# The runtime bounds check on the three table words of an expert turn

### Which function is being tuned?

```python
def reference(...):
    attn_out = _attn_ref(q, k, v, n_sink, window)      # (4, 8, 768, 64): sinks and a window of 128
    x = attn_out.transpose(0, 2, 1, 3).reshape(3072, 512)
    x = _moe_ref(x, w_in, w_out)                        # h = x @ w_in; (h * cos(h)) @ w_out, d_ff 2048
    return _moe2_ref(x, ...)

def _moe2_ref(x, modality_id, w_gate, modality_bias, w1, w2):
    logits = x @ w_gate + modality_bias[modality_id]
    e_idx = np.argmax(logits, axis=1)
    ...
    for e in range(E):                                  # 8 experts, w1[e] 512x1024, w2[e] 1024x512
        mask = e_idx == e
        if not mask.any():
            continue
        h = np.maximum(x[mask] @ w1[e], 0.0)
        out[mask] = gate_w[mask, None] * (h @ w2[e])
    return out
```

### Which lines change?

The function `turn_of` gives the load a reason to leave the runtime bounds check out; this argument goes away, so that the builder adds its own check of each word against `min_val` and `max_val`. The function is called for turn 0 and for each turn of the loop, on TensorE, ScalarE and VectorE.

```diff
         def turn_of(engine, r):
 
             _, values = nc.values_load_multi_w_load_instructions(
                 table[0:1, 4 * r + T_START:4 * r + T_WHOLE + 1] if isinstance(r, int) else table[0:1, bass.ds(4 * r + T_START, 3)],
-                engines=[engine], min_val=0, max_val=MAXT,
-                skip_runtime_bounds_check_because="sums of tile counts made on the chip, which add up to MAXT at most")
+                engines=[engine], min_val=0, max_val=MAXT)
             return values
```

### What did one profiled run look like?

How to read it: one execution, slowest core, us unless ns; L and a number is a source line. 1 busy time by engine, 2 the same in 40 slices (tenths; PEclk the granted TensorE clock), 3 DMA queues, 4 the chain that set the end, 5 groups by cost and what they waited for, 6 DMA issues and landing times.

```text
span 1056.6 us, 18441 instructions
## 1 busy us (share of the span) xinstructions
PE 1045.6 (99%) x5854; PEld 900.3 (85%) x5855; DVE 680.2 (64%) x1507; ACT 468.8 (44%) x975; POOL 284.3 (27%) x374
## 2 busy tenths in 40 slices
PE   8999999999999999999999999999999999999997
PEld 8999999888888888888888887888988998899996
DVE  7899999866687568748757867976852222622223
ACT  6888888755433343333334335335442222521222
POOL 6888888501000000000000000431332232322222
PEclk9999999999999999999999999999999999999999
DMA  6677788525220010002002000002372101311100
GB/s 198 203 217 213 203 252 261 184 82 161 80 80 1 1 60 21 1 0 80 1 1 81 1 1 37 7 23 81 122 261 79 56 31 54 109 54 60 39 20 21
DMA packets 57358, 90.71 MB, mean 86 GB/s; under 512 B 11470, under 2 KB 40526, under 8 KB 57168
## 3 DMA queue, kind: packets, MB, share of 16 engines
q1 hardware_dynamic: 50816, 75.17, 22.5%
q0 software_dynamic: 6208, 14.40, 4.2%
q10 hardware_dynamic: 272, 0.39, 0.2%
HBM read 70.86 MB, written 21.69 MB: 88 GB/s over the span
## 4 chain that ended last, share of the span: by engine, by line
PE 93%; POOL 3%; DMA 1%; issue 1%; DVE 1%; ACT 0%; POOLq 0%; SPq 0%; DVEq 0%; ACTq 0%
PE twin L1869 25%; PE bank L1919 13%; PE twin L1919 13%; PE twin L1991 12%; PE twin L2006 12%; PE bank L1791 6%; PE bank L1770 2%; PE twin L1758 2%; PE twin L1757 2%; PE bank L1798 2%; POOL k_lo L660 1%; PE bank L1957 1%; POOL qs L662 1%; PE bank L1808 1%; DMA raw_k<-k_twice 1%
## 5 line engine op out<-in xcount | busy, mean ns | idle before, releaser
L731 POOL DMA_INDIRECT list_scratch<-entry,slot_i x24 | 26.9, 1121 | 471.6 <-DVE slot_i L1491 460.4
L1869 PE MATMUL twin<-x_hi,w_hi 128*128 128x512 f32 x380 | 151.1, 398 | 0.0
L1869 PE MATMUL twin<-x_hi,w_lo 128*128 128x512 f32 x380 | 150.4, 396 | 0.0
L1869 PE MATMUL twin<-x_lo,w_hi 128*128 128x512 f32 x380 | 150.3, 396 | 0.0
L1991 PE MATMUL twin<-xg_both,w_hi 128*128 128x256 f32 x768 | 140.2, 282 | 0.3 <-DVE xg_both L1517 0.2
L1617 DVE SCALAR_TENSOR_TENSOR g_lo<-twin,g_hi 128x256 fp32r<-128x256 f32 x96 | 40.8, 425 | 142.2 <-ACT g_hi L1041 142.0
L1991 PEld LDWEIGHTS twin<-xg_both,w_hi 128*128 128x128 f32 x768 | 121.8, 188 | 7.1 <-issue 1.0
L1005 ACT ACTIVATE turns<-turns 128x512 f32<-128x512 f32 x96 | 60.7, 632 | 132.0 <-DVE turns L1394 132.0
L1376 DVE CUSTOM_DVE_ANT_0 whole<-y_sb,raw 128x512 f32<-128x512 f32 x160 | 109.8, 686 | 1.9
L997 ACT ACTIVATE turns<-twin 128x512 f32<-128x512 f32 x95 | 56.6, 596 | 117.1 <-PE twin L1869 117.0
L1991 PE MATMUL twin<-xg_both,w_lo 128*128 128x256 f32 x384 | 107.2, 279 | 0.0
(11 more groups left out here) (247 smaller groups left out, 2420.7 us busy)
## 6 DMA issues: line engine op xcount, KB each, us to landing
raw<-w_expert SPq DMA_DIRECT2D x24, 512.0 KB, 5.4
raw_q<-q_twice SPq DMA_DIRECT2D x31, 384.0 KB, 3.8
raw<-w_dense SPq DMA_DIRECT2D x16, 512.0 KB, 4.6
raw_k<-k_twice SPq DMA_DIRECT2D x16, 448.0 KB, 3.9
raw_k<-k_twice SPq DMA_DIRECT2D x16, 416.0 KB, 4.7
v_sb<-v_n SPq DMA_DIRECT2D x16, 384.0 KB, 4.2
xT_scratch<-x_stage SPq DMA_DIRECT2D x16, 384.0 KB, 3.8
x_raw<-xT_scratch SPq DMA_DIRECT2D x6, 1024.0 KB, 5.4
```

Of the source, the lines that this page charges most:

```text
L1869: last = pe.matmul(hidden_bank(c, f)[:, :], a[:, w], b[:, k, :], start=k == 0 and x == 0, stop=k == KD - 1 and x == 2)
```

### How long did it take before?

| | |
|---|---|
| time, median of 3 runs | 1058.18 us (1057.99 to 1058.22) |
| the profiled execution, its own span | 1056.6 us |
| TensorE matmuls busy | 1045.6 us, 99% of the span |
| VectorE busy | 680.2 us, 64% |
| ScalarE busy | 468.8 us, 44% |
| GpSimd busy | 284.3 us, 27% |
| expert weight loads of 512 KB | 24, eight to an expert |
| TensorE's share of the chain that ended last | 93% |

### Faster or slower?

The kernel needs nearly the same time, 0.19% more.

| | before | changed |
|---|---|---|
| median | 1058.08 us (1057.58 to 1058.48, 19 runs) | 1059.97 us (1059.67 to 1060.74, 19 runs) |
| span of the profiled execution | 1056.6 us | 1058.3 us |
| instructions | 18441 | 18495 |

The ratio is 1.0019, with a 95% interval of 1.0012 to 1.0026. The kernel is 1.89 us slower: a loss that is clear of the noise. The middle of the interval lies just inside the 0.2% band, its upper end outside. The loss is 0.9 us more than was forecast, and within the forecast range.

What follows compares the result with a forecast made beforehand. TensorE was taken to set the expert stage's time, with VectorE just as close at the turn. Checks exposed at two to three turns add 0.4 to 1.8 us, likeliest 1.0 us, giving 1059.1 us, range 1057.9 to 1061.2 us.

Steps and rivals of the forecast that it cites:

- nothing comes back: Whole kernel: the change removes nothing and shortens no path, only moved waits could; faster by over 0.2% got chance 0.03.
- run side by side: Three checked loads each on TensorE, ScalarE and VectorE: a turn is lengthened by the slowest engine, not the sum.
- no slack at the turn behind the tail tile: Expert turn after the tail tile: TensorE's block takes 4.51 us against 4.26 us, and VectorE is just as close.
- the price of three words' tests: Register tests of three words against 0 and the maximum at each load: put at 0.2 to 0.6 us.
- idle time of 1.37 us on GpSimd: Between gate copy and next transfer: semaphore wait, one checked table load and issue; a check is only part of it.
- VectorE's 0.77 us at a turn: Between VectorE's last tail operation and its next: everything at the turn, three-word load and branches, was said to fit there.
- two to three turns: Expert turns where the tests are exposed, nearly all on the path: 0.4 to 1.8 us in all, likeliest 1.0 us.
- the 0.25 us by which the first block behind the turn was longer before: TensorE's block of 36 matmuls after the tail tile: 4.51 us against 4.26 us, taken as a turn's present cost.
- The strongest way to a slower kernel: Each word's test costs about 0.3 us, 2.7 us over three turns, ending at 1060.9 us; slower by over 0.2%: chance 0.20.

### Why was the prediction right, and what it mis-sized?

**The main cause.** The builder's check of a word is two instructions in the engine's sequencer, a fused pair of compares (146 to 190 ns) and an assert (18 to 33 ns), with gaps of about 0.03 us. Three words take 0.70 us on ScalarE and 0.85 us on VectorE. An expert turn comes three times on the path, at each of them some engine has no slack, and the three turns lost 0.73, 0.85 and 0.45 us. Their sum is 2.03 us; the end of the program took 0.26 us less in this execution, and the medians of 19 runs each differ by 1.89 us.

**Right: what the change adds, and that nothing comes back.** The forecast said that the change adds register instructions at three loads per engine, that they run side by side so that the slowest counts, and that TensorE and VectorE have no slack at the turn behind the tail tile. With the checks on ScalarE and VectorE together the kernel lost 2.03 us, where alone they lost 1.65 and 1.41 us: a maximum per turn, not a sum. With the check on TensorE alone and a clamp on the others it lost 1.07 us: 0.82 us at that one turn, and 0.18 us at turn 0, as with the clamp alone. With nine clamps and no check at all it lost 0.23 us, so new instructions as such do not make the loss.

**Mis-sized: the price of three words' tests.** The forecast put them at 0.2 to 0.6 us, from an idle time of 1.37 us on GpSimd that holds such a check among other things, and from VectorE's 0.77 us at a turn. They measured 0.70 to 0.85 us. That everything VectorE does at the turn fits in its idle 0.77 us was a wrong reading: in the trace before, its load of the three words began at 901.2 us, while its last tail operation still ran (until 901.68), and the load by itself took 0.77 us.

```profile
L445 DVEq TENSOR_LOAD <-table x1: 767/767/767, 901.2 to 901.2; - x1
```

From that load to the next operation passed 1.25 us, so the idle time is no upper bound for register work. And no bound was needed, since the kernel before already ran the same check on other loads. The 1.37 us on GpSimd hold one, listed with 166 and 26 ns. VectorE's checked load of a count, ahead of turn 0 in the trace before, has the price of one word in plain sight:

```profile
L1729 DVEq TENSOR_LOAD <-table x1: 299/299/299, 772.9 to 772.9; - x1
L1729 DVEq FUSED_REGOPS  x1: 190/190/190, 773.2 to 773.2; - x1
L1729 DVEq SEQ_ASSERT  x1: 23/23/23, 773.4 to 773.4; - x1
```

Three times 213 ns is 0.64 us, and with the gaps 0.85 us. With that price at "two to three turns" the forecast would have been +1.7 to +2.5 us, with the measured +1.89 us inside. The forecast's own sum, +0.4 to +1.8 us, missed it by a little; it was the stated range, up to 3 us above the kernel before, that held it. So the mechanism was right, and that the number fell within the range owes something to its width.

**Half right: which turns are exposed.** The forecast knew one turn from the trace and allowed for two or three. All three are exposed, but each through another engine. With the check on one engine alone, ScalarE or VectorE is enough at turn 0 for the full 0.7 us, and TensorE's checks are hidden behind them. At turn 1 TensorE and VectorE tie (0.82 and 0.85 us alone), and ScalarE follows with 0.51 us. At turn 2 it is ScalarE alone (0.46 us; the other two 0.01 and 0.04 us). ScalarE was not named in the forecast's list of engines without slack, and it is the one whose checks by themselves cost most (+1.65 us). Of the 0.25 us by which the first block behind the turn was longer before, only 0.09 us was VectorE's wait, as the kernel with the check on TensorE alone shows.

**The alternative that was named.** The strongest way to a slower kernel was put at 0.3 us a word, three words, three turns, 2.7 us. The price was near (0.23 to 0.28 us a word); the exposure was not full at turn 2 (0.45 us). These two make the distance between 2.7 us and the measured 1.9 us, and they are why the result stayed within 0.2%, though only just: the upper end of its interval is 1.0026.

**What stays open.** When all checks were kept but moved away from the turns, into the tiles and behind them, the kernel still lost 1.33 us; with the moved checks in and behind the tail tiles left out it lost 0.75 us. In the traces, one execution each, these took 0.20 us at turn 1 and 0.7 us at the end of the program; the intervals of the two medians overlap. The end grew only behind the issue of the last scatter: its landing took 2.7 us in both kernels that had such checks and 1.9 to 2.2 us in all the others. Why is not shown.

### What carries over to other kernels?

Register work at a dynamic branch is in no busy time, so cost it from the listing of a checked load by line: about 0.25 us for each word that is checked on two sides, half of that where one bound is known, and 0.15 us for a clamp of three words. Do not take an engine's idle time for an upper bound of it: the sequencer can begin while the engine's last operation still runs. The price is paid once per turn by the latest engine, whatever its busy share, so taking it from an engine gains nothing at a turn where another is as late. Inside a long tile with matmuls queued the same checks cost nothing that a trace shows, 33 of them on TensorE here; that cover ends, as the kernel with twice the checks showed with 0.77 us lost ahead of its last tail tile. Right behind a load that a branch waits for, the checks are on the path of every engine that has no slack there.

### What did the runs show of the hardware?

- The register load from SBUF took 0.28 to 0.32 us for one word and 0.71 to 0.78 us for three, so a further word costs about 0.22 us (an estimate from the two): loading a word that is not needed is nearly as dear as checking one.
- One fused operation clamped all three words in 148 to 185 ns (medians of the three engines), while three fused operations were used for three two-sided checks. A plain compare took 34 to 47 ns.
- A gap of 2.09 us of TensorE was followed, 1.4 us after its end, by a granted clock of 0.52 for about 3.3 us, and 1.5 us were lost on top of the gap; behind a gap of 0.81 us at the same place the clock stayed at 1.00.
